# First chunk of a gated-attention and two-MLP kernel: decay tree on two engines, attention output straight in the MLP's layout, weight splits on two engines

**Profile.** One profiled execution on the slowest core, in us unless ns is written; L12 is line 12 of the kernel. 1 busy time (PEld: TensorE's weight loads), 2 busy tenths in 40 slices (PEclk: granted clock), 3 DMA queues, 4 the chain that ended last, 5 costly groups with the idle time before them and its releaser, 6 DMA issues.

```text
span 587.4 us, 13828 instructions
## 1 busy us (share of the span) xinstructions
PE 553.2 (94%) x5922; PEld 486.2 (83%) x5922; DVE 291.5 (50%) x538; ACT 244.8 (42%) x532; POOL 106.5 (18%) x132
## 2 busy tenths in 40 slices
PE   5688878999999999999999999999999999999997
PEld 5477778889888898989889998888888888888885
DVE  5788658773585469366825577322132221322211
ACT  2651875365528433853465556312232122321222
POOL 6835311360046015402500000000000000000000
PEclk9589998999999999999999999999999999999999
DMA  8243271102110301210002900000001000010001
GB/s 225 97 144 108 59 191 42 34 3 64 31 35 15 80 2 35 59 35 3 3 2 72 417 4 0 1 0 1 0 2 54 1 1 0 0 55 1 0 2 54
DMA packets 10669, 28.35 MB, mean 48 GB/s; under 512 B 1840, under 2 KB 4848, under 8 KB 9840
## 3 DMA queue, kind: packets, MB, share of 16 engines
q1 hardware_dynamic: 10208, 26.88, 14.6%
q10 hardware_dynamic: 400, 0.58, 0.4%
HBM read 24.51 MB, written 2.36 MB: 46 GB/s over the span
## 4 chain that ended last, share of the span: by engine, by line
PE 71%; DVE 13%; ACT 6%; issue 5%; POOL 2%; DMA 1%; SPq 1%; DVEq 0%; ACTq 0%
PE g_ps L1015 7%; PE v_ps L1015 7%; PE g_ps L1016 7%; PE g_ps L1017 7%; PE v_ps L1017 7%; PE v_ps L1016 7%; PE o_ps L1021 6%; PE o_ps L1015 4%; PE o_ps L1016 4%; PE o_ps L1017 4%; PE o_ps L1022 3%; DVE arena L707 2%; DVE w_lo L353 2%; PE a_ps L911 2%; DVE arena L774 2%
## 5 line engine op out<-in xcount | busy, mean ns | idle before, releaser
L849 DVE TENSOR_TENSOR hid<-v_ps,hid 128x256 f32<-128x256 f32 (+1 forms) x108 | 55.4, 513 | 196.9 <-PE v_ps L1017 174.5
L660 ACT ACTIVATE h_both<-hid 128x256 fp32r<-128x256 f32 (+1 forms) x108 | 52.7, 488 | 169.4 <-DVE hid L849 169.0
L1015 PE MATMUL g_ps<-x_hi,w_hi 128*128 128x256 f32 (+1 forms) x324 | 105.6, 326 | 3.1 <-ACT hid L644 2.6
L1015 PE MATMUL v_ps<-x_hi,w_hi 128*128 128x256 f32 (+1 forms) x324 | 105.7, 326 | 0.0
L1016 PE MATMUL g_ps<-x_lo,w_hi 128*128 128x256 f32 (+1 forms) x324 | 103.4, 319 | 0.0
L1017 PE MATMUL g_ps<-x_hi,w_lo 128*128 128x256 f32 (+1 forms) x324 | 103.4, 319 | 0.0
L1016 PE MATMUL v_ps<-x_lo,w_hi 128*128 128x256 f32 (+1 forms) x324 | 103.2, 318 | 0.0
L1017 PE MATMUL v_ps<-x_hi,w_lo 128*128 128x256 f32 (+1 forms) x324 | 103.0, 318 | 0.0
L644 ACT ACTIVATE hid<-g_ps 128x256 f32<-128x256 f32 (+1 forms) x108 | 49.0, 454 | 126.1 <-PE g_ps L1017 125.5
L477 POOL TENSOR_TENSOR arena<-arena 112x256 f32<-112x256 f32 x82 | 79.7, 987 | 102.9 <-PE a_ps L911 91.4
L1021 PE MATMUL o_ps<-h_both,w_hi 128*128 128x512 f32 x216 | 82.2, 410 | 3.1 <-DVE w_lo L353 3.1
(11 more groups left out here) (94 smaller groups left out, 688.6 us busy)
## 6 DMA issues: line engine op xcount, KB each, us to landing
x<-wts SPq DMA_DIRECT2D x18, 384.0 KB, 4.8
arena<-wts SPq DMA_DIRECT2D x6, 1152.0 KB, 11.2
arena<-w_t SPq DMA_DIRECT2D x6, 448.0 KB, 4.6
arena<-r_t SPq DMA_DIRECT2D x12, 192.0 KB, 3.5
arena<-v_s SPq DMA_DIRECT2D x6, 384.0 KB, 3.3
arena<-k_t SPq DMA_DIRECT2D x5, 448.0 KB, 4.7
out<-x SPq DMA_DIRECT2D x4, 384.0 KB, 2.9
out<-x SPq DMA_DIRECT2D x3, 256.0 KB, 2.2
```

Source lines behind the costliest of these rows:

```text
L660: nc.scalar.activation(h_part(i, h_hi), hid[:, i % 2, 0:width(n)], ACT.Copy)\
L849: nc.vector.tensor_tensor(both, v_ps[:, 0:width(n)], both, ALU.mult).then_inc(hid_done, 1)
L1015: nc.tensor.matmul(o, w_hi[w][:, f], hi, start=start, stop=False)
```

**Old kernel.**

- time, median of 3: 590.9 us (590.44 to 591.25)
- profiled execution, its own time: 589.17 us
- span of the profile: 587.4 us
- TensorE matmul busy: 553.2 us (94%)
- VectorE, ScalarE, GpSimd busy: 291.5, 244.8, 106.5 us
- first MLP product starts: 40.96 us

**Computes.**

```python
def _attn_ref(r, k, v, w, u):            # B, H, S, D = 2, 8, 768, 48
    state = np.zeros((B, H, D, D))
    for t in range(S):
        cur = np.einsum('bhd,bhe->bhde', u[None] * kt, vt)
        y[:, :, t] = np.einsum('bhd,bhde->bhe', rt, state + cur)
        state = wt[:, :, :, None] * state + np.einsum('bhd,bhe->bhde', kt, vt)
...
def _moe_ref(x, w_gate, w_val, w_out, rms_g):     # 1536 tokens, 384 -> 1536 -> 384
    xn = x / np.sqrt(np.mean(x * x, axis=-1, keepdims=True) + 1e-06) * rms_g
    g = xn @ w_gate
    return g * (1.0 / (1.0 + np.exp(-g))) * (xn @ w_val) @ w_out
...
    return _moe2_ref(_moe_ref(attention output))  # (x @ w_a) * (x @ w_b) @ w_out
```

**Modification.** For chunk 0 only, VectorE makes the first level of the decay tree and GpSimd each later level just before it is used. The attention product runs ahead of the transposes of k, on v columns that the host has padded with zeros (`v_first`) so that the result stands in the MLP's layout: no eviction, no repack, the norm reads PSUM. The state starts as a copy and not as a multiply and an add. A Silu on one column follows the first reciprocal root. Of the eighteen weight low parts of the first MLP, GpSimd makes eight, two after chunk 0 and six after its updates of chunk 1; the others move on VectorE, as do the high parts on ScalarE and the order of the loads.

```diff
-FIRST = dict(diag=(9, 13), r_flat=(None, None), k_token=15, kt_copy=(20, 21), attend=16, evict=(17, 18),
-             sums=(18, 19), s_update=33, mean=19, inverse=20, newton=22, norm=24, split=25)
+FIRST = dict(diag=(9, 13), r_flat=(None, None), k_token=17, kt_copy=(19, 19), attend=16, evict=(17, 18),
+             sums=(None, None), s_update=29, mean=18, inverse=20, newton=22, norm=24, split=25)
-WARM_FIRST, WARM_LEVEL, WARM_TAIL, WARM_BETWEEN = 12, 0, 0, 14
+WARM_FIRST, WARM_LEVEL, WARM_TAIL, WARM_BETWEEN = 18, 0, 0, 8
-EARLY_HI = (2, 3, 4, 5, 6, 7)
-EARLY_LO = (12, 13, 14, 15)
-SPLIT_STEPS = (0, 1, 2, 3, 4, 4, 4, 5, 5, 6, 6, 8, 9, 9)
+EARLY_HI = {0: (0, 1, 2), 2: (3, 4), 4: (5,), 28: (6, 7), 29: (8,), 30: (9,)}
+FIRST_HI = {0: (10,), 1: (11,), 2: (12,), 3: (13,), 4: (14,), 5: (15,), 6: (16,), 7: (17,)}
+EARLY_LO = {11: (0, 1), 13: (2,), 14: (3,)}
+POOL_LO = (4, 5, 12, 13, 14, 15, 16, 17)
+POOL_EARLY = 2
+FIRST_LO = {0: (6,), 1: (7,), 2: (8,), 3: (9,), 4: (10,), 5: (11,)}
...
             load_wr(0)
-            load_v(0)
-            sp.dma_start(gcol[:], g_col).then_inc(g_in, 16)
             sp.wait_ge(k_in, 16)
             sp.wait_ge(w_in, 16)
-            for s in range(RAW_SLOTS):
+            for s in range(RAW_SLOTS - 2):
+                raw_load(s)
+            for part in range(2):
+                sp.dma_start(v_wide[part], v_first[:, part]).then_inc(v_first_in, 16)
+            sp.dma_start(gcol[:], g_col).then_inc(g_in, 16)
+            load_v(0)
+            for s in range(RAW_SLOTS - 2, 2 * RAW_SLOTS):
                 raw_load(s)
             for q in range(NQ):
                 if q + 1 < NQ:
-                    if q != 1:
-                        load_wr(q + 1)
+                    load_wr(q + 1)
                     load_k(q + 1)
-                repack(q)
+                if q:
+                    repack(q)
                 if q + 1 < NQ:
                     load_v(q + 1)
                 if q == 0:
-                    for s in range(RAW_SLOTS, RAW_SLOTS + 10):
-                        raw_load(s)
-                    load_wr(2)
-                    for s in range(RAW_SLOTS + 10, NSTEPS):
+                    for s in range(2 * RAW_SLOTS, NSTEPS):
                         raw_load(s)
...
+            pool.wait_ge(w_in, 16)
+            for li in range(NL):
+                if li:
+                    tree_step(0, li)
+                for c in range(B):
+                    update_k(0, li, c)
+            pool.wait_ge(k_upd, update_n(0, NL - 1, B - 1))
+            pool.wait_ge(y_done, B)
+            nc.gpsimd.memset(place["flat"][ROWB // 2:ROWB], 0.0).then_inc(pool_set, 1)
+            pool.wait_ge(pool_set, 4)
+            for n in POOL_LO[:POOL_EARLY]:
+                low_part(nc.gpsimd, pool, n).then_inc(wlo_pool, 1)
+            for q in range(1, NQ):
+                if q <= 2:
+                    pool.wait_ge(wlo_pool, (POOL_EARLY, len(POOL_LO))[q - 1])
                 build_tree(q)
                 for li in range(NL):
                     for c in range(B):
                         if q < NQ - 1 or li < NL - 1:
                             update_k(q, li, c)
+                if q == 1:
+                    pool.wait_ge(k_upd, update_n(q, NL - 1, B - 1))
+                    for n in POOL_LO[POOL_EARLY:]:
+                        low_part(nc.gpsimd, pool, n).then_inc(wlo_pool, 1)
...
                     nc.scalar.activation(square_sum, inv, ACT.Abs_reciprocal_sqrt).then_inc(root_done, 1)
+                    if q == 0:
+                        nc.scalar.activation(hid[:, 0, 0:1], ones[:, 0:1], ACT.Silu)
...
-            nc.vector.memset(y_ps[:], 0.0).then_inc(zeroed, 1)
-            nc.vector.memset(o_ps[0][:], 0.0).then_inc(zeroed, 1)
-            nc.vector.memset(place["st"], 0.0).then_inc(zeroed, 1)
+            dve.wait_ge(w_in, 16)
+            double_products(nc.vector, LEVELS[0]).then_inc(tree_done, 1)
...
+                        for c in range(B):
+                            t = slice(c * C, (c + 1) * C)
+                            last = nc.vector.scalar_tensor_tensor(xr[:, i, t], y_rows(0, c)[:, i], gcol[:, i:i + 1],
+                                                                  inv[:, t], ALU.mult, ALU.mult)
...
+            def first_attend(c):
+                if c == 0:
+                    pe.wait_ge(v_first_in, 32)
+                for k in range(KD):
+                    for part in range(2):
+                        for half in range(2):
+                            o = y_bank(0, c)[ROWB * half:ROWB * (half + 1), k * C:(k + 1) * C]
+                            h = 2 * (KD if part else k) + half
+                            last = nc.tensor.matmul(o, v_wide[part][:, c, k, half, :], amat[:, c, h, :],
+                                                    start=part == 0, stop=part == 1)
+                last.then_inc(y_done, 1)
```

More of the change, by code:

```diff
@@ L61 @@
 HSLOTS = 4
+RAW_SLOTS = 6
 SLOTS = 3 * NJ
@@ L73 @@
 NSTEPS = 3 * NJ // 2
-RAW_SLOTS = 6
 EPS = 1e-6
@@ L142, in constant_columns, with splits_at, build @@
     return np.concatenate(cols, 1).astype(np.float32)
-def splits_at(i, early):
+def splits_at(i, first):
     if i < NJ:
-        return [n for n in range(early, NSTEPS) if SPLIT_STEPS[n - len(EARLY_LO)] == i]
+        return first.get(i, ())
     return [NSTEPS + n for n in range(NSTEPS) if (NQ - 1) * NJ + free_step(ORDER2[n]) == i]
-def build(nc, r_t, k_t, w_t, v_s, u_col, g_col, shape_consts, wts1, wts2, out):
+def build(nc, r_t, k_t, w_t, v_s, v_first, u_col, g_col, shape_consts, wts1, wts2, out):
     ctx = ExitStack()
@@ L202, in build @@
         squares = place["sq"][0:ROWS].rearrange("p (g t) -> p g t", g=PAIRS)
-        first_squares = hid[0:ROWS, 1].rearrange("p (g t) -> p g t", g=PAIRS)
+        first_squares = [part.rearrange("p (k t) -> p k t", k=KD) for part in (place["sq"][:, 0:KD * C], hid[:, 1, 0:KD * C])]
         st = place["st"][0:ROWS].rearrange("p (c g e) -> p c g e", c=B, g=PAIRS)
-        raw1 = x2[:, :, :].rearrange("p k t -> p (k t)")
-        raw2 = arena
+        raw1 = x2[:, :, :].rearrange("p k t -> p (k t)").rearrange("p (z a f) -> p z a f", a=2, f=DM)
+        raw2 = arena.rearrange("p (z a f) -> p z a f", a=2, f=DM)
+        v_wide = [place[name][:, 0:B * DM].rearrange("p (c k h f) -> p c k h f", c=B, k=KD, h=2)
+                  for name in ("flat", "xr")]
         g_ps = psum("g_ps", [P, 512])
@@ L221, in build @@
         v_in, u_in, g_in = sem("v_in"), sem("u_in"), sem("g_in")
+        v_first_in = sem("v_first_in")
         raw1_in = [sem(f"raw1_in{s}") for s in range(NSTEPS)]
         raw2_in = [sem(f"raw2_in{t}") for t in range(NSTEPS // 3)]
-        whi_done, wlo_done = sem("whi_done"), sem("wlo_done")
+        whi_done, wlo_done, wlo_pool = sem("whi_done"), sem("wlo_done"), sem("wlo_pool")
         tree_done, k_upd, ku_done = sem("tree_done"), sem("k_upd"), sem("ku_done")
@@ L272, in y_bank, with y_rows @@
             return (a_ps[0] if q else o_ps[0]) if c else y_ps
-        def squares_of(q, c):
-            return first_squares if c and q == 0 else squares
+        def y_rows(q, c):
+            rows, parts = (ROWS, PAIRS) if q else (P, KD)
+            return y_bank(q, c)[0:rows, 0:parts * C].rearrange("p (g t) -> p g t", g=parts)
         def mean_bank(q):
@@ L331, in block_products, with double_products @@
             return tree[:, B * PAIRS * C - 2 * n:B * PAIRS * C - n]
+        def double_products(engine, L):
+            two = block_products(L).rearrange("p (b two) -> p b two", two=2)
+            return engine.tensor_tensor(block_products(2 * L), two[:, :, 0], two[:, :, 1], ALU.mult)
         def totals(L, c, which):
@@ L340, in build, with weight_tiles, weight_parts @@
         block = ctx.enter_context(nc.Block())
-        def low_part(engine, queue, n):
[L344 to L348, removed]
+        def weight_tiles(w, s):
+            (m0, j0), (m1, j1) = weight_step(s)
+            return w[:, m0:m1 + 1, j0, :] if m0 != m1 else w[:, m0, j0:j1 + 1, :]
+        def weight_parts(n):
+            s = n if n < NSTEPS else ORDER2[n - NSTEPS]
+            return weight_tiles(w_hi, s), weight_tiles(w_lo, s), raw1[:, n % RAW_SLOTS] if n < NSTEPS else raw2[:, s]
+        def low_part(engine, queue, n):
             queue.wait_ge(whi_done, n + 1)
-            src = raw[:, z:z + STEP_W].rearrange("p (a f) -> p a f", a=2)
-            hi, lo = ((w[:, m0:m1 + 1, j0, :] if m0 != m1 else w[:, m0, j0:j1 + 1, :])
-                      for w in (w_hi, w_lo))
+            hi, lo, src = weight_parts(n)
             return engine.tensor_tensor(lo, src, hi.bitcast(F32), ALU.subtract)
         def wait_split(queue, n):
-            queue.wait_ge(wlo_done, n + 1)
+            if n in POOL_LO:
+                queue.wait_ge(wlo_pool, POOL_LO.index(n) + 1)
+            else:
+                queue.wait_ge(wlo_done, n + 1 - len([z for z in POOL_LO if z < n]))
         @block.sync
@@ L392, in repack @@
             def repack(q):
```

(135 more changed lines are left out.)

**Outcome.** New time over old: 1.0071, so slower.

| | before | changed |
|---|---|---|
| time, median of 6 | 591.1 us (589.9 to 592.6) | 596.1 us (592.8 to 597.0) |
| span of the profile | 587.4 us | 594.2 us |

The ratio is 1.0071 with a 95% interval of 1.005 to 1.0091: the change made the kernel slower by 0.5 to 0.9%. The executions of one kernel lie some 3 to 4 us apart and a trace is of one of them, so a difference of 1 or 2 us between two traces can't be put down to an edit without the medians.

What follows compares the result with a forecast made beforehand. Mostly matmuls, left unchanged, fill the 591 us, so only waits of the first 100 us can be won. Sum: 590.9 + 0.5 at the front - 6 in the second stretch = 585.4 us, range 581 to 589.5.

Steps and rivals of the forecast that it cites:

- the size of that wait: Level 0 of chunk 1, where TensorE needs ku: start at 44 to 45.5 us, gain up to 0.5, loss up to 1.
- the head start: First weight product, at 40.96 us before: 2 to 3 us earlier, then spent at the next chunk's level 0.
- strongest way to the other side: Late k load, TensorE idle 5 us before level 0, then lower clock: loses 4 at front, wins 2 later, about 593 us.
- The other condition of that case: In the slower case at about 593 us, GpSimd's last low parts come after the step that needs them.
- second stretch: From 62 to 75.8 and 88 to 100 us: 7.9 us of idle and clock loss, 6 counted as won.
- The two waits it named: Second stretch: 3.1 us for a low part, 3.1 us for square sums that stood behind low parts on VectorE.

Runs made afterwards that it cites:

- the kernel with both order edits: The changed kernel with chunk 1's w, r and k loads ahead of two weight loads and ku ahead of ScalarE's four high parts: 588.9 us, ratio 0.9975.

**Why the prediction was wrong.**

The prediction was 585.4 us, 5.5 us faster; the kernel took 596.1 us in place of 591.1.

**The main cause.** The changed kernel issues the loads of chunk 1's w, r and k behind two weight loads, and those wait until GpSimd has made two low parts after chunk 0. So k's load was issued at 41.24 us in place of 30.22 and took 8.86 us. TensorE's next work was level 0 of chunk 1, which needs `ku`, the product of k and the column u that ScalarE makes; TensorE stood 7.44 us for it and then worked until 57 us at a granted clock of 0.50. Level 0 started 7.5 us later than before, and the profiled span grew by 6.8 us. Runs show it from both sides. With the loads of w, r and k put ahead of those two weight loads, the changed kernel took 592.2 us; with ku also made ahead of ScalarE's four high parts, 588.9 us, faster than the kernel before (ratio 0.9975, 0.9956 to 0.9994). And the kernel before, with nothing but its k load issued at 41.12 us, took 597.3 us (ratio 1.012, 1.0094 to 1.0146).

**The step that failed: the size of that wait.** The prediction named the place and the mechanism: the head start is spent where TensorE waits for ku, since the loads stand behind GpSimd's low parts and ScalarE makes four high parts first. It put level 0 at 44 to 45.5 us, so at most 1 us late, and charged 0.5 us for it in its sum; it was 51.94. Two sizes were short. The first is the time of issue: GpSimd's second early low part ended at 39.45 us, and a load issued at 41.24 lands at 45.9 even if it takes 4.7 us, the median of the k loads in the trace before; with 1.7 us for ku that puts level 0 at 47.6 us (an estimate from these figures). The second is the transfer, 8.86 us and not 4.7. From 40 to 49 us the DMA engines were 97% busy at 224 GB/s: two weight tiles, w, r, k and v were all issued within some 4 us, and k was the last but one. The median was no measure for a load at the end of such a pile; with the loads put ahead of the two weight loads k still took 7.3 us, and 9.2 us in the kernel with both order edits, where the kernel before had it in 3.5 us. The prediction also set level 0 behind ku in the kernel before. Ku was ready at 43.2 us there, and the trace names VectorE's state update, which ended at 44.3, as what released level 0 at 44.41.

The prediction did give a late k, an idle stretch of 5 us and the lower clock behind it as its strongest way to the other side, at 593 us; that is what came, with 7.4 us. The other condition of that case, GpSimd's last low parts coming after their step, shows in no wait of TensorE from 40 to 105 us.

**The head start.** The prediction had the first weight product 2 to 3 us earlier, from the repack, the evictions and a tree made level by level. It was 1.4 us later. Repack and evictions did go, but three hold-ups took their place. TensorE stood 3.48 us in the levels of chunk 0 where the kernel before stood 0.86; in the kernel with both order edits, loading the v columns only behind those levels cut the gap from 2.94 to 0.46 us and moved the first product from 42.92 to 40.31 us. GpSimd's update beside VectorE's low parts took up to 2.80 us where the median of such updates was 0.62, and VectorE's Newton step, which refines the reciprocal root, 1.79 us beside GpSimd's low part in place of 0.42; again in the kernel with both order edits, giving all early low parts to VectorE behind its last wait brought both back and moved the first product from 42.92 to 39.72 us. Yet no gain is shown (588.7 us against 588.9), because TensorE then waited 4.56 us for ku in place of 2.39: right in the prediction was that a head start is spent there.

**The second stretch.** The prediction counted 6 of 7.9 us as won from 62 to 100 us. The two waits it named were removed: 3.1 us for a low part went, and 3.1 us for the square sums fell to 0.2. From level 0 of chunk 1 to the mean square of that chunk the changed kernel won 2.6 us (46.15 us in place of 48.72), although that stretch began at the lower clock: its first products took 5.36 us in place of 3.10. The kernel before, with its k load alone put late, is the nearer comparison, since it too started level 0 late (50.56 us) and at a clock of 0.50: it needed 51.7 us for the stretch. Against that the change is some 5 us better, near the 6 that were counted, as an estimate from one execution of each. Then 1.4 us went again before the next chunk's mean square. In the rows the stall moved behind the mean square, as a wait of 2.0 us for a Silu that ScalarE made after a high part and a table load of 1.28 us, with a granted clock of 0.79 in the 8 us after 100; no run took this wait away, so that it is the reason is not shown.

**On two engines sharing the work.** Giving low parts to GpSimd held up VectorE for as long as GpSimd's instruction lasted: GpSimd's second early low part ended at 39.45 us, the Newton step that had started at 37.93 ended at 39.72. The Trainium skill, "SBUF — State Buffer", section "Who interferes with whom", says that a VectorE instruction with two SBUF inputs contends with a GpSimd instruction that reads SBUF, and calls the port pair that they share an exclusive lock; this trace agrees, with 1.79 us against 0.43 once the low part was elsewhere.

**What to carry to other kernels.**

When a weight load is made to wait for an engine, look at every load behind it in the same queue: what the next stage needs first must be issued ahead of loads that wait. Price a load by what is in the queues with it at that moment, and from the moment it can be issued, not by its median: here 7.3 to 9.2 us against 4.7. A head start at one point is worth only what the next external wait, here the next chunk's k, lets through.

**What the runs showed of the hardware that was not expected.**

- TensorE's gap in the levels of chunk 0, which the profile puts down to nothing it shows, followed the data loads: 0.86 us before, 3.48 in the change, 2.9 to 4.3 in the four other kernels with the same early loads, 0.46 with 1.2 MB of them moved behind. In the change it ended at 21.02 us, 1 us after the DMA engines had fallen idle. That TensorE waited for its own instructions there would fit, and the traces point to it without naming it. In all six traces of the changed kernel and its variants the gap stands behind the 22nd matmul of the same group, whatever its length. The profile has DMA queues of kind "instruction", and in each of the eight traces a packet of 16 KB of one of them (q8) begins 2.2 to 2.8 us before TensorE goes on: at 18.7 us in the change, at 16.9 us in the kernel with the v loads behind, whose DMA engines were falling idle by then. Whose instructions the packet holds is in no trace. The Trainium skill, "Runtime: NRT & Kernel Launch", section "Instruction fetch mechanics", has an engine fetch its code through a DMA queue of its own and calls the cost mostly hidden; if this gap is such a fetch, it was not hidden.
- After the idle stretch of 7.4 us, and 2.5 us of idle before the products ahead of it, TensorE's granted clock was 0.50 from 49 to 57.5 us, though the engine was busy again from 51.94 us; it stood at 1.00 from 62 us. In the kernel before, the same levels ran at 1.00. The long wait is not needed for it: with ku early and a wait of 2.39 us the granted clock was 0.50 from 46 to 54 us, and with the v loads behind, after 2.84 us of idle ahead of the first product and a wait of only 0.46 us, it was 0.50 from 43 to 47 us.
